# Local attention and two expert layers: the matmul groups of a pair of heads in another order

### What does this kernel compute?

```python
def sm_attn(qq, kk, vv):
    s = scale * np.matmul(qq, kk.transpose(0, 1, 3, 2))
    a = np.exp(s - np.max(s, axis=-1, keepdims=True))
    return np.matmul(a / (np.sum(a, axis=-1, keepdims=True) + 1e-09), vv)
q_d = q.reshape(B, H, S // 4, 4, D).mean(axis=3)      # k_d and v_d likewise
out_up = np.repeat(sm_attn(q_d, k_d, v_d), 4, axis=2)
mask = np.abs(pos[:, None] - pos[None, :]) < 4
scores = np.where(mask, scale * np.matmul(q, k.transpose(0, 1, 3, 2)), -1e9)
...                                                   # softmax, times v
x = (out_up + out_local)                              # tokens x 512
x = (((x @ w1) * (x @ w2)) @ w3) @ w_out              # 512 -> 1024 -> 1024 -> 512
# second layer: e = argmax(x @ w_gate), out = gate * relu(x @ ew1[e]) @ ew2[e]
```

### What was edited?

The order of a pair's groups on TensorE is changed, and the orders of ScalarE and VectorE within a pair follow it. What each group computes, the buffers and the transfers stay as they are.

```diff
@@ TensorE
             def scores(i, b, n):
+                scores_local(i, b, n)
                 scores_means(i, b)
-                scores_local(i, b, n)

             def pair(i, b, n, ahead=2, fold=True):
                 if ahead == 2:
                     scores(i + 2, b, n + 1)
+                values_local(i, b, n)
+                values_means(i, b)
+                if ahead:
+                    transposes(i + 1, 1 - b, (0,))
                 if fold:
                     if b == 0:
                         pe.wait_ge(s_foldfree, n + 2)
                     pe.wait_ge(s_w3lo, i + 3)
                     settled(pe)
                     half_fold(n + 2, b, b, FOLD_BANK)
-                values_local(i, b, n)
-                if ahead:
-                    transposes(i + 1, 1 - b, (0,))
-                values_means(i, b)
                 if ahead:
                     transposes(i + 1, 1 - b, (1, 2))
...
             values_local(i, 0, i // 2)
+            values_means(i, 0)
             transposes(i + 1, 1, (0,))
             pe.wait_ge(s_foldfree, KF)
             pe.wait_ge(s_w2lo, 1)
             product_half(0, 0, 1, x0_s)
-            values_means(i, 0)
             transposes(i + 1, 1, (1, 2))
@@ ScalarE
             def pair(i, b, n, ahead=2, w3=True, piece=False, fold=True):
                 if ahead == 2:
+                    exp_local(i + 2, b)
                     exp_means(i + 2, b)
-                    exp_local(i + 2, b)
+                take_means(i)
+                if ahead:
+                    copy_transposes(i + 1, (0,))
                 if w3:

                     w3_hi(1 - b, n + 1 + b)
+                if piece:
+                    piece_hi(i, b, n)
                 if fold and b == 1:
                     fold_hi(n + 2, FOLD_BANK)
-                if piece:
-                    piece_hi(i, b, n)
-                if ahead:
-                    copy_transposes(i + 1, (0,))
-                take_means(i)
                 if ahead:
                     copy_transposes(i + 1, (1, 2))
@@ VectorE
-            def softmax(i, b):
-                max_means(i)
-                max_local(i, b)
+            def norm_means(i, b):
                 norm(i, s_dnorm, pd[b][:], NW, ND, SD, 1)
...
+            def softmax(i, b):
+                max_local(i, b)
+                max_means(i)
+                norm_local(i, b)
...
                 if ahead:
                     softmax(i + 2, b)
-                    norm_local(i + 2, b)
+                    norm_means(i + 2, b)
+                combine(i, hp, batch)
                 if fold and b == 1:
                     fold_lo(batch * 2 + (hp // 2 + 2), FOLD_BANK)
-                combine(i, hp, batch)
```

More of the change, by code:

```diff
@@ L1165, in _ @@
             wo_hi(HK + 1)
-            exp_means(0, 0)
+            exp_local(0, 0)
             wo_hi(HK + 2)
             wo_hi(HK + 3)
-            exp_local(0, 0)
+            exp_means(0, 0)
             w3_hi(2, 0)
@@ L1173, in _ @@
             copy_transposes(0, (0, 1, 2))
+            exp_local(1, 1)
             exp_means(1, 1)
-            exp_local(1, 1)
             w3_hi(0, 1)
@@ L1398, in norm @@
                 ts(inv_all[:, cols], sums, 1e-9, None, ALU.add).then_inc(s_norm, 1)
-                dve.wait_ge(s_norm, i * 4 + 3 - 2 * step)
+                dve.wait_ge(s_norm, i * 4 + 1 + 2 * step)
                 nc.vector.reciprocal(inv_all[:, cols], inv_all[:, cols]).then_inc(s_norm, 1)
-                dve.wait_ge(s_norm, i * 4 + 4 - 2 * step)
+                dve.wait_ge(s_norm, i * 4 + 2 + 2 * step)
                 tt(probs, probs, inv_all[:, cols].unsqueeze(2).to_broadcast([P, n, k]), ALU.mult
                    ).then_inc(done, 1)
-            def softmax(i, b):
-                max_means(i)
-                max_local(i, b)
+            def norm_means(i, b):
                 norm(i, s_dnorm, pd[b][:], NW, ND, SD, 1)
@@ L1453, in _ @@
             wo_lo(HK)
-            max_means(0)
             dve.wait_ge(s_band, 7)
@@ L1457, in _ @@
             max_local(0, 0)
+            max_means(0)
             wo_lo(HK + 1)
@@ L1460, in _ @@
             wo_lo(HK + 3)
-            norm(0, s_dnorm, pd[0][:], NW, ND, SD, 1)
             norm_local(0, 0)
+            norm_means(0, 0)
             fold_lo(0, 5)
             softmax(1, 1)
-            norm_local(1, 1)
+            norm_means(1, 1)
             fold_lo(1, 6)
```

### What did one profiled run look like?

One profiled execution on the slowest core, in us unless ns is written; L12 is line 12 of the kernel. 1 busy time (PEld: TensorE's weight loads), 2 busy tenths in 40 slices (PEclk: granted clock), 3 DMA queues, 4 the chain that ended last, 5 costly groups with the idle time before them and its releaser, 6 DMA issues.

```text
span 701.7 us, 16107 instructions
## 1 busy us (share of the span) xinstructions
PE 678.1 (97%) x6029; PEld 607.2 (87%) x6030; DVE 397.5 (57%) x946; ACT 270.1 (38%) x596; POOL 166.1 (24%) x181
## 2 busy tenths in 40 slices
PE   5999999799999999999999999998989999999996
PEld 3777778599899899899899899887979989989894
DVE  6667777643237647457367388644628557265370
ACT  5465654532212122212113124325526556365341
POOL 2787767230000100100100201133030320302011
PEclk9999999999999999999999999999999999999998
DMA  9988876810310020020100360515456476375311
GB/s 275 236 234 229 222 210 169 232 28 1 121 46 0 1 45 0 10 35 0 42 3 0 81 228 7 160 36 191 164 189 212 150 247 221 124 242 189 128 34 39
DMA packets 46488, 83.87 MB, mean 120 GB/s; under 512 B 10858, under 2 KB 21100, under 8 KB 46320
## 3 DMA queue, kind: packets, MB, share of 16 engines
q1 hardware_dynamic: 41952, 72.26, 34.1%
q0 software_dynamic: 4496, 11.07, 5.0%
HBM read 73.83 MB, written 11.18 MB: 121 GB/s over the span
## 4 chain that ended last, share of the span: by engine, by line
PE 93%; DVE 2%; issue 1%; DMA 1%; ACT 1%; SPq 0%; POOL 0%; DVEq 0%; POOLq 0%
PE ps L828 29%; PE ps L947 16%; PE ps L939 15%; PE ps L870 14%; PE ps L704 6%; PE ps L767 3%; PE ps L746 2%; PE ps L729 2%; PE ps L750 2%; PE ps L779 1%; PE ps L719 1%; PE ps L929 1%; DMA w_r<-in_w3t 1%; PE ps L998 1%; DVE x_s L1340 0%
## 5 line engine op out<-in xcount | busy, mean ns | idle before, releaser
L828 PE MATMUL ps<-x_s,w_s 128*128 128x384 f32 x1152 | 203.4, 336 | 0.0
L828 PEld LDWEIGHTS ps<-x_s,w_s 128*128 128x128 f32 x1152 | 201.4, 189 | 0.6 <-issue 0.2
L947 PE MATMUL ps<-w_s,h_s 128*128 128x512 f32 x504 | 116.9, 391 | 0.9 <-DVE h_s L1340 0.9
L939 PE MATMUL ps<-x_s,w_s 128*128 128x256 f32 (+2 forms) x768 | 110.0, 303 | 3.3 <-issue 2.8
L939 PEld LDWEIGHTS ps<-x_s,w_s 128*128 128x128 f32 x768 | 108.4, 190 | 4.9 <-issue 3.7
L947 PEld LDWEIGHTS ps<-w_s,h_s 128*128 128x128 f32 x504 | 93.9, 188 | 20.3 <-DVE h_s L1340 1.1
L870 PE MATMUL ps<-w3o_s,h_s 128*128 128x512 f32 x432 | 101.0, 391 | 0.0
L870 PEld LDWEIGHTS ps<-w3o_s,h_s 128*128 128x128 f32 x432 | 80.4, 188 | 16.2
L1493 DVE CUSTOM_DVE_ANT_0 junk<-x_sb,wg 128x512 f32<-128x512 f32 x128 | 88.3, 690 | 4.1 <-DVE logits L1493 1.3
L1486 DVE TENSOR_TENSOR p_sb<-a_sb,ps 128x384 f32<-128x384 f32 x48 | 26.6, 555 | 107.3 <-ACT a_sb L1192 105.5
L609 POOL DMA_INDIRECT expert_lists<-entry,slot x18 | 19.9, 1103 | 280.2 <-DVE slot L1529 276.6
(11 more groups left out here) (149 smaller groups left out, 665.9 us busy)
## 6 DMA issues: line engine op xcount, KB each, us to landing
e_raw<-in_ew SPq DMA_DIRECT2D x16, 2048.0 KB, 8.4
qk_b<-in_qk SPq DMA_DIRECT2D x16, 582.0 KB, 4.8
v_b<-in_v SPq DMA_DIRECT2D x16, 288.0 KB
x_rows<-x_sb SPq DMA_DIRECT2D x18, 256.0 KB, 4.2
w_r<-in_w3t SPq DMA_DIRECT2D x16, 256.0 KB, 3.4
vw_b<-in_vwin SPq DMA_DIRECT2D x16, 240.0 KB, 3.4
vw_b<-in_vwin SPq DMA_DIRECT2D x16, 192.0 KB, 4.0
w_r<-in_wo SPq DMA_DIRECT2D x8, 256.0 KB, 5.8
```

The lines of the kernel that those rows point to most:

```text
L828: mm = nc.tensor.matmul(ps[:, 2 * (f % 2) + w, 0:C], w_s[:, s, col:col + P], xs[:, r, k, :], start=(k == 0 and n == 0), stop=(k == KD - 1 ...
L939: mm = nc.tensor.matmul(ps[:, f % 2, 0:width], w_s[:, s, k * FF + f * P:k * FF + (f + 1) * P], x_s[:, r, k, c0:c0 + width], start=(k == 0 ...
L947: mm = nc.tensor.matmul(ps[:, 4 + m, :], h_s[:, s, f, P * m:P * (m + 1)], w_s[:, r, col:col + D], start=(f == 0 and n == 0), stop=(f == KF ...
```

### How fast was the old version?

| | |
|---|---|
| time, median of 3 runs | 700.9 us (698.59 to 704.13) |
| the profiled execution's own time | 703.41 us |
| its span | 701.7 us |
| granted TensorE clock, mean | 0.992 |
| busy: PE | 678.1 us (97%) |
| busy: DVE | 397.5 us (57%) |
| busy: ACT | 270.1 us (38%) |
| busy: POOL | 166.1 us (24%) |
| chain that ended last, share of PE | 93% |

### What did the forecast say?

TensorE was taken to set the pace in the attention stage. Minus 6 us for fewer shape changes plus 1.5 us for a later copy gave about minus 4.5 us: 696.5 us, between 691 and 702.

### Did it help?

Change in run time: -0.46%.

| | before | after |
|---|---|---|
| median, 20 runs each | 701.76 us (698.59 to 705.02) | 698.84 us (696.14 to 703.91) |
| ratio after/before | | 0.9954, 95% interval 0.9937 to 0.9971 |
| span of the profiled execution | 701.7 us | 697.5 us |
| granted TensorE clock, mean | 0.992 | 0.993 |

The kernel is 0.46% faster, some 3 us, which is clear of noise and smaller than 1%.

A forecast was written before the change was run, and what follows sets the result against it.

The forecast's parts named there:

- The main cause: Attention stage, TensorE: regrouped matmuls change array shape four times per pair instead of seven, saving 0.1 to 0.2 us each.
- The size of the gain in the loop: Attention pairs on TensorE: 0.3 to 0.6 us saved per pair, 4 to 8 us over 12 to 14 pairs.
- The loss at the end: Last pairs: TensorE, already waiting 1.48 us, gets ScalarE's transpose copy about 1.3 us later; plus 1.5 us.
- The way to slower: Pairs: GpSimd's value means late, TensorE waits 0.9 us in each of 12, 708 us; slower by over 1%: chance 0.07.

### Why was the prediction right?

The prediction was 696.5 us in a range of 691 to 702; 698.84 us were measured, 2.9 us less than before, where the sum had given 4.5 us less. Another 0.9 us of the distance comes from the starting point: the sum began at 700.9 us, the median of 3 runs, and over 20 runs the kernel before took 701.76 us.

**The main cause, as predicted.** The time comes from fewer changes of array shape on TensorE, which paces the attention: four instead of seven per pair. A pair fell from 8.06 us to 7.63 us in the mean of ten. That changes of shape cost this much was shown by adding some, with no work added and no wait in the pairs that were measured: with 4 local-value products moved into the middle of the fold, two more changes per pair, a pair took 0.40 us longer (7.97 us), and the kernel came out level with before (704.79 us beside 704.20 us); with the same products in three places of the fold, six more changes, a pair took 1.12 us longer (8.69 us) and the kernel was 1.8% slower than before. That is 0.19 to 0.20 us for each. No run cut the fold with products of its own shape; but where the fold stands between transposes of its own shape it takes 2.85 us, 0.04 us over an unbroken stretch. The prediction estimated 0.1 to 0.2 us from the idle weight loads (0.36 and 0.20 us) and from a fold that took 2.99 us where an unbroken stretch gives 2.81 us; three times 0.16 us (8.06 less 7.57, by three) lies in that. The page TensorEngine Tiling (Array Packing) of the Trainium skill, under Key Properties, says: "Changing tiling mode (not just tile) drains the TensorE". The traces agree: each added pair of boundaries between shapes costs 0.37 to 0.40 us, while the local values (38 rows by 64) run in among the means' scores (64x64) with nothing between.

**The size of the gain in the loop, right.** Forecast were 4 to 8 us over 12 to 14 pairs, and 6 us went into the sum; from the second pair of the loop to the end of the last one with a fold, eleven pairs, it took 83.80 us (37.00 to 120.80) instead of 88.62 us (35.79 to 124.41), 4.8 us less.

**The loss at the end, right in size, in part by luck.** The copy that ScalarE makes in the last pair with scores was said to come about 1.3 us later, behind the means' exponentials and the means' copy. TensorE's wait for it grew by 1.3 us, from 1.48 to 2.75. The copy itself came only 0.9 us later in its pair (6.5 us after the pair's first scores instead of 5.6); the rest is that TensorE, with fewer changes of shape, asked for it 0.4 us sooner.

**Losses that were not in the sum.** The start was left out. There the new order of ScalarE delays the rounding of a block of w3 and, through GpSimd, the first value means; TensorE waits 0.8 and 0.5 us for them, and the second pair of the loop starts 1.2 us later than before (37.00 against 35.79 us). A wait of 0.3 us for a copy in the first pair without a fold was left out too. 4.8 less 1.2 less 1.3 less 0.3 is 2.0 us, to which the shapes in the last pairs, outside the loop, add a few tenths; 2.9 us were measured. With the order of ScalarE changed at both ends outside the loop, so that it rounds two blocks of w3 and makes the late copy ahead of the exponentials, the wait for the block of w3 was gone, the one for the late copy was 0.33 us, and the kernel took 698.04 us against 704.20 us of before, 0.86% less instead of 0.46%.

**The way to slower, right in mechanism, small in size.** The value means of GpSimd were said to meet TensorE's request with almost no slack, and, if it came to it, to cost 0.9 us per pair (which over 12 pairs gives 707 us rather than the 708 us stated). They do meet: ScalarE's rounding starts 1.2 us later in the pair than before (5.0 instead of 3.8 us after its first scores; 1.7 us were expected), and TensorE asks for the value means some 3.6 us earlier. The timeline of GpSimd in the kernel after:

```profile
61.83 0.73 POOL L538 TENSOR_TENSOR vm<-half_v 72x256 f32<-72x256 f32 x1
```

It ends at 62.56 us, and TensorE's means' values start at 62.79 us, 1.37 us after the record of 70 local values ahead of them. Where nothing is waited for, that is 1.23 us. In every second pair from 44.60 to 98.17 us this costs 0.10 to 0.18 us (with a fold that takes 0.05 us longer there, these pairs take 7.69 to 7.76 us instead of 7.53), some 0.6 us in all.

**What the prediction did not see, and what cost nothing.** ScalarE's and VectorE's part of the change was taken as a follower of TensorE's. It is a condition of it: with TensorE's order alone the kernel took 710.71 us, 1.2% more than before, since TensorE then waits up to 1.42 us in every second pair for a copy that ScalarE makes only after the fold. And with the fold alone put back between scores and local values the kernel took 712.7 us, 1.2% more than before; about half of what a pair lost against the kernel after is that the last transposes then follow closely on the first ones, which use the same PSUM bank, and wait for its copy.

**What of the two profiles is hardly an effect of the change.** The profiled executions differ by 4.2 us, and at the end of the attention by 6.2 us, more than the 2.9 us of the medians. In the profile of before TensorE stood still for 2.69 us in the middle of the local values near 127 us, which the trace puts down to "issue", and the granted clock was 0.72 in the mean from 128 to 134 us, behind it: the groups from 130.28 to 133.96 us took 3.68 us, where the same groups take 2.11 us at the full clock (114.28 to 116.39). After, the same place took 0.55 us, with the full clock behind it. That makes 3.7 of the 6.2 us. In the expert layers after lost 2.0 us at two such places: 0.6 us of standing still and 1.5 us of lower clock. Each kernel has one profile, so it is not shown whether such stretches belong to a kernel or only to a run. The 20 runs of the kernel after spread from 696.14 us (mean granted clock 0.994) to 703.91 us (0.985), so the clock differs between runs of one kernel; and the other terms, without these places, come near the 2.9 us.

### What carries over to other kernels?

Where one engine paces a stage and its waits are nil, look at what stands between its groups: on TensorE, group matmuls of the same array shape, and count the changes of shape that are left. Price one by a cut in a long product that moves work and adds none. Then check what the new neighbours cover: a group between two users of one PSUM bank may be what hides the copy between them, and the copying engine has to be given its new order in the same step, the pairs outside the loop included.

### What did the runs show of the hardware?

At the full granted clock a change of array shape costs TensorE 0.16 us in the mean of the three that were taken away (among 128x128, 128x64, 64x64 and 64x32), and 0.19 us where six were added (from 128x128 to 64x64 and back). It shows as no idle time of TensorE, only as idle time of the weight loads, and is read from one group's start to the next. Matmuls of 38 rows and 64 columns behind those of 64x64 are no change.

Just behind the loop of pairs every kernel has a stall of TensorE without a named releaser. It took 2.69 us before, 0.55 us after, 4.28 us with the fold put back, 1.39 us with both ends changed, 2.96 us with TensorE's order alone, and 2.28 and 2.41 us with one and three cuts. The stretches of the kernel with the fold put back, 128 to 140 us (length, busy time of each engine, granted clock, DMA share, GB/s):

```profile
128.00:134.00 6.00, 5.50 (x204) 4.66 (x204) 3.70 (x9) 2.24 (x6) 4.21 (x5) 1.00 0.63 144
134.00:140.00 6.00, 1.89 (x47) 1.82 (x49) 3.06 (x10) 1.69 (x7) 1.98 (x2) 0.71 0.56 162
```

Between 134 and 140 us TensorE was busy for 1.89 us, and the granted clock fell, in the mean of the stretch to 0.71, a mixture of its two levels (1.2 and 2.4 GHz). The 8 means' values behind the stall took 1.16 us to the next start, against 0.64 us elsewhere. What makes the stall was not tried.

A wait for another engine is followed by the same. After the 2.75 us wait for ScalarE's copy in the kernel after, the granted clock was 0.61 from 134 to 136 us and 0.53 from 136 to 138 us, and 12 matmuls of 128x384 took 3.8 us to the next start, against 2.2 us from 140.47 us on. Before, behind the wait of 1.48 us, they took 3.8 us too. So a wait of TensorE cost more than its own length here, though not each time: behind 1.39 us (both ends changed) the clock was 0.52 from 125 to 127 us, while behind 1.87 us near 524 us (before) it stayed at 1.00.
